# Attention loads issued one step ahead, and the work of its first and last steps reordered

## The chip, the cores and the metric

The program runs on one core of a Trainium2 chip. The core's engines run side by side and meet at semaphores: TensorE (PE, its weight loads PEld), VectorE (DVE), ScalarE (ACT), GpSimd (POOL) and SyncE (SP), which here only issues DMAs. The metric is the device time of one execution in microseconds (us). Before the change it is 852.72 us, the median of three runs (851.76, 852.72 and 856.30).

## The reference

Three layers follow one another; everything is float32. The first is a gated linear attention over 4 sequences, 8 heads, 768 tokens and 40 channels a head, with a state per head and a stabiliser m:

```python
m_new = np.maximum(f_gate[:, :, t] + m, i_gate[:, :, t])
f_stab = np.exp(f_gate[:, :, t] + m - m_new)
i_stab = np.exp(i_gate[:, :, t] - m_new)
C = f_stab * C + i_stab * outer(v_t, k_t);  n = f_stab * n + i_stab * k_t
y_t = sigmoid(o_gate_t) * (C @ q_t) / max(|n . q_t|, 1)
```

Its 3072 tokens of 320 numbers go through a mixture of 8 experts, each token through the expert with its greatest logit (`relu(x @ w1[e]) @ w2[e]`, with F = 1024, times two gates), and then through a gated layer of width 1536 behind a root-mean-square norm.

## The kernel before, in words

**Attention** runs in NT = 24 steps. Step n handles sequence b = n % 4 and its chunk c = n // 4 of 128 tokens. A step's inputs are four loads by SP into buffers kept per sequence: `qk_sb` (queries and keys), `kv_tok` (keys and values by token), `og_tok` (output gates), and, from the second chunk on, `carry`, the factors by which the state of the chunk before fades. Carry rows, `bias_key` and `bias_query` come from a DRAM table, `gate_rows`, that the kernel itself writes, one chunk c at a time: `rows_store(c)` writes it, and `group_rows(c)` waits until it has landed and loads the key rows. Each engine's instructions stand in the order in which the code is written; nothing moves them. A buffer is protected by counting semaphores.

In pass i of the loop PE does `scores(i+1)` (L1532), `bias(i+2)` (L1523), `gate_turn(i+1)` (L1510), `head_columns(i-1)` (L1556), `attend(i)` (L1571 with the old state, L1580 with the chunk's own tokens) and `increments(i)` (L1545). ACT does `gate_copy(i+1)` (L819), `weights(i+2)` (L797), `gates(i+2)` (L805, reads `og_tok`), `fade(i)` (L790, reads `carry`) and `double_tail(i-2)` (L829). DVE does `gated_heads(i-1)` (zT, L1047), `update(i-1)` (state, L1066, needs the fade), `probs(i+1)` (L1053) and the division of step i-1 (`floor` to `head_sum`, L1075 to L1097). POOL does `carried(i+1)` (qa, L681), masks and the indirect store of finished tokens (`scatter`, L691).

SP's order sets when loads start. In before's loop pass n it issues `query_rows(n+1)`, `carry_rows(n)`, which waits for the fade of step n-4, `loads(n)` and `gate_load(n)`, and at n % 4 == 2 also the row store and the waiting key rows of the chunk after next.

**Routing and experts.** After each group of four steps DVE chooses an expert per token (`choose`), its row in `x_by_expert` (`rank_*`) and its factor (`gate_end`); then POOL can scatter the group. Two expert tiles of 256 tokens are picked early (`pick_expert`, `pick_rows`). `x_load(0)` waits for the scatters of groups 0 to 3, `x_load(1)` for group 4, `x_load(2)` for group 5. A tile then needs `x_turn` (L1607), `x_low` and `w1_low` on DVE (the low parts of its inputs and of half of w1; L1167 and L1169, L1176 and L1179), two matmul stages (L1615, L1688 to L1690), and so on for 19 tiles, then the last layer. The DVE also computes the tables that name the expert and the row of tiles 2 and up, between the work of tiles 0 and 1.

Of the kernel before, what the change touches and what calls it, by code (L numbers as in the profile page):

```python
# [32 lines left out]
P = 128  # L33
# [49 lines left out]
def build(nc, qk, tok, o_tok, ig, fg, wg, wog, w1, w2, wgv, wou, rms_g, out):  # L83
    with ExitStack() as ctx:
# [170 lines left out]
        rows_scanned = sem("rows_scanned")  # L255
        row_exp = sem("row_exp")
# [119 lines left out]
        def _(sp):  # L376
# [3 lines left out]
            def loads(n):  # L380
                c, b = divmod(n, B)
                i = b * NC + c
                if c == 0:
                    sp.wait_ge(qk_cleared, n + 1)
                else:
                    sp.wait_ge(chunk_done, n - B + 1)
                for r in range(2):
                    sp.dma_start(qk_sb[b][64 * r:64 * r + D].rearrange("p w a t -> p (w a t)"),  # L388
                                 qk[i * 2 * D + r * D:i * 2 * D + (r + 1) * D, :]).then_inc(qk_in[b], 16)
                wait(sp, update_ready, n - B + 1)  # L390
                sp.dma_start(kv_tok[b][:], tok[i * P:(i + 1) * P, :]).then_inc(tok_in[b], 16)

# [41 lines left out]
            gate_load(0)  # L434
            rows_store(0)
            group_rows(0)
            query_rows(0)
            loads(1)
            gate_load(1)
            for n in range(1, B):  # L440
                query_rows(n)
            loads(2)
            gate_load(2)
            loads(3)
            gate_load(3)
# [5 lines left out]
            for n in range(B, NT):  # L451
                if n + 1 < NT:
                    query_rows(n + 1)
                carry_rows(n)
                loads(n)
                gate_load(n)
                if n % B == 2 and n // B + 1 < NC:
                    rows_store(n // B + 1)
                    group_rows(n // B + 1)
# [302 lines left out]
        def _(act):  # L762
# [13 lines left out]

            def selected(b):
                nc.scalar.activation(bias_query[b][:], select[:].unsqueeze(2).to_broadcast([P, H, P]), ACT.Copy).then_inc(select_copied, 1)
# [80 lines left out]
            key_rows(0)  # L859
            first_high()  # L860
            route_loads()
            gates(0)
            selected(1)
            gate_copy(0)
            key_rows(1)
            for h in range(2):
                weights(0, h)
            later_high()
            carry_exp(1)
# [3 lines left out]
            selected(2)  # L873
            selected(3)

            for i in range(NT):
                if i + 1 < NT:
                    gate_copy(i + 1)
                if i % B == 3 and i >= B:
                    gate_exp(i // B - 1)  # L880
                if i + 2 < NT:
                    weights(i + 2, 0)
                    weights(i + 2, 1)
                    gates(i + 2)
                if i + 2 < NC:
                    carry_exp(i + 2)
                if B <= i < NT - B:
                    fade(i)
# [108 lines left out]
        def _(dve):  # L997
# [243 lines left out]
            row(dve.memset(later_keep[:], 1.0))  # L1241
            row(dve.memset(later_drop[:], 0.0))
            rsettle()
            row(dve.memset(later_keep[:, :, 0:1], 0.0))
            row(dve.memset(later_drop[:, :, 0:1], NEG))
            rsettle()
# [11 lines left out]
            for i in range(NT + 1):  # L1258
# [11 lines left out]
                if i % B == 3 and c >= 1:  # L1270
                    rank_choose(c - 1)
                    rank_sum(c - 1)
                    rank_index(c - 1)
                if i == NT - 1:
                    pick_rows(1)
                    w1_low(0, 0)
                if i == NT:
                    x_low(0, TE)
                if i + 1 < NT:
# [9 lines left out]
                if i % B == 3 and c >= 1:  # L1289
                    gate_end(c - 1)  # L1290
                if i == NT - B - 2:
# [3 lines left out]
                if i == NT - 2:  # L1295
                    pick_expert(1)
            choose(NC - 1)
            gate_begin(NC - 1)
            w1_low(0, 1)
# [490 lines left out]
```

## Time and profile before

| | |
|---|---|
| three runs | 851.76, 852.72, 856.30 us |
| profiled execution, its own time | 854.48 us |
| its span, first to last instruction | 852.7 us |
| PE busy; PEld | 806.8 us (95%); 731.9 us (86%) |
| DVE; ACT; POOL | 517.1 (61%); 388.3 (46%); 143.5 (17%) |
| DMA | 115.68 MB, mean 136 GB/s |
| mean granted TensorE clock | 0.963 of full speed |

The span leaves out 1.78 us that the execution's own time has around it. The busy shares are means over three stages; attention fills about the first 167 us, and the experts start in its last steps. The page's slices show the clock below full speed in the first eight slices of 21.3 us, and later at 0.9 or above. A row of a timeline gives an instruction's start and length; the bracket behind it gives the idle time of its engine just before and what ended that.

### The profile page before, as it was taken

The page shows a single profiled execution, that of the slowest core. Times are in us where ns is not written, and L with a number is a line of the kernel's source. Part 1 is how long each engine was busy: PE and PEld are TensorE (multiplying, and loading weights), DVE is VectorE, ACT ScalarE, POOL GpSimd, SP SyncE. Part 2 cuts the span into 40 slices and gives each one's busy share as a digit, 9 for nine tenths or more (in the row PEclk, how much of TensorE's full clock was granted, in tenths as well). Part 3 has the DMA queues.
Part 4 walks back from the last instruction along what each step waited for, and adds up shares of the span by engine and source line. Part 5 has one row for each costly group of instructions (what it writes and reads, how often), then busy time and mean ns, then how long its engine had stood idle before and what let it go on. Part 6 is the DMA issues. An engine that isn't in the chain of part 4 may idle for free.

```text
span 852.7 us, 17718 instructions
## 1 busy us (share of the span) xinstructions
PE 806.8 (95%) x5941; PEld 731.9 (86%) x5941; DVE 517.1 (61%) x1069; ACT 388.3 (46%) x761; POOL 143.5 (17%) x209
## 2 busy tenths in 40 slices
PE   6899898788999999999989999999999999999994
PEld 3678787688999999999988898888888888888884
DVE  7468777898886877878764353354354354354331
ACT  5345544356777777787752323322323233233221
POOL 6346756430000000000000001001001001001001
PEclk8789989789999999999999999999999999999998
DMA  3766778997999899899921002001000100100000
GB/s 104 182 188 197 211 194 232 316 276 246 299 292 276 259 289 284 251 280 294 304 72 38 1 1 69 1 2 37 31 0 31 37 0 31 37 0 31 1 1 31
DMA packets 74587, 115.68 MB, mean 136 GB/s; under 512 B 10904, under 2 KB 43192, under 8 KB 74536
## 3 DMA queue, kind: packets, MB, share of 16 engines
q1 hardware_dynamic: 71128, 106.34, 42.3%
q0 software_dynamic: 2688, 8.68, 2.9%
q8 instruction: 27, 0.44, 0.2%
q14 instruction: 24, 0.20, 0.1%
q10 hardware_dynamic: 720, 0.02, 0.0%
HBM read 97.18 MB, written 17.83 MB: 135 GB/s over the span
## 4 chain that ended last, share of the span: by engine, by line
PE 72%; DMA 8%; SPq 6%; DVE 6%; issue 4%; ACT 2%; POOL 1%; DVEq 0%; POOLq 0%; ACTq 0%
PE psum L1615 41%; PE psum L1738 5%; PE psum L1737 5%; PE psum L1736 5%; PE psum L1688 3%; PE psum L1690 3%; PE psum L1689 3%; DMA gate_rows<-later_parts 3%; DMA w_raw<-w 2%; DMA og_tok<-o_tok 2%; PE psum L1556 1%; PE psum L1715 1%; PE psum L1580 1%; SPq L405 1%; SPq L388 1%
## 5 line engine op out<-in xcount | busy, mean ns | idle before, releaser
L1471 DVE TENSOR_TENSOR gated_lo<-gated,gated_hi 128x512 fp32r<-128x512 f32 x72 | 49.9, 692 | 182.2 <-ACT gated_hi L959 182.2
L954 ACT ACTIVATE sigm_sb<-psum 128x512 f32<-128x512 f32 x72 | 43.1, 598 | 249.6 <-PE psum L1615 249.6
L1615 PE MATMUL psum<-nT_hi,w_gv_hi 128*128 128x512 f32 x432 | 122.2, 391 | 1.8 <-DVE nT_lo L1458 1.8
L1615 PE MATMUL psum<-nT_lo,w_gv_hi 128*128 128x512 f32 x432 | 121.9, 390 | 0.0
L1615 PEld LDWEIGHTS psum<-nT_lo,w_gv_hi 128*128 128x128 f32 x432 | 81.1, 188 | 17.8
L1615 PEld LDWEIGHTS psum<-nT_hi,w_gv_hi 128*128 128x128 f32 x432 | 78.6, 188 | 14.4 <-issue 2.1
L1736 PE MATMUL psum<-w_out_hi,gated_hi 128*128 128x320 f32 x288 | 89.1, 309 | 0.0
L1738 PE MATMUL psum<-w_out_hi,gated_lo 128*128 128x320 f32 x288 | 89.0, 309 | 0.0
L1737 PE MATMUL psum<-w_out_lo,gated_hi 128*128 128x320 f32 x288 | 88.9, 309 | 0.0
L1615 PE MATMUL psum<-nT_hi,w_gv_lo 128*128 128x512 f32 x288 | 88.7, 389 | 0.0
L753 POOL DMA_INDIRECT out<-out_rows,slot_idx x24 | 23.1, 963 | 387.8 <-ACT out_rows L968 382.3
L1615 PE MATMUL psum<-xT_hi,first_hi 128*128 128x256 f32 (+1 forms) x456 | 78.5, 281 | 2.9 <-DVE first_hi L1179 2.6
L1688 PE MATMUL psum<-second_hi,hT_hi 128*128 128x320 f32 x248 | 78.5, 317 | 2.2 <-DVE hT_lo L1192 2.1
L1615 PE MATMUL psum<-xT_lo,first_hi 128*128 128x256 f32 (+1 forms) x456 | 78.6, 281 | 0.0
L1690 PE MATMUL psum<-second_hi,hT_lo 128*128 128x320 f32 x248 | 76.6, 309 | 0.0
L1689 PE MATMUL psum<-second_lo,hT_hi 128*128 128x320 f32 x248 | 76.5, 309 | 0.0
L849 ACT ACTIVATE second_hi<-w_raw 128x640 fp32r<-128x640 f32 x76 | 54.0, 735 | 32.2 <-PE psum L1690 29.5
L1615 PEld LDWEIGHTS psum<-xT_hi,first_hi 128*128 128x128 f32 x456 | 65.7, 193 | 3.4 <-DVE first_hi L1179 2.8
L843 ACT ACTIVATE first_hi<-w_raw 128x1536 fp32r<-128x1536 f32 x38 | 61.3, 1614 | 15.9 <-DMA w_raw<-w 15.9
L1186 DVE TENSOR_TENSOR second_lo<-w_raw,second_hi 128x640 fp32r<-128x640 f32 x76 | 59.5, 823 | 10.7 <-ACT second_hi L849 9.9
L1615 PEld LDWEIGHTS psum<-xT_lo,first_hi 128*128 128x128 f32 x456 | 65.1, 193 | 0.0
L1615 PEld LDWEIGHTS psum<-nT_hi,w_gv_lo 128*128 128x128 f32 x288 | 54.1, 188 | 11.5
(240 smaller groups left out, 1559.2 us busy)
## 6 DMA issues: line engine op xcount, KB each, us to landing
w_raw<-w SPq DMA_DIRECT2D x38, 640.0 KB, 6.4
w_raw<-w SPq DMA_DIRECT2D x38, 512.0 KB, 4.5
w_raw<-w SPq DMA_DIRECT2D x76, 128.0 KB, 4.8
kv_tok<-tok SPq DMA_DIRECT2D x24, 324.0 KB, 5.5
qk_sb<-qk SPq DMA_DIRECT2D x48, 160.0 KB
x_tile<-x_by_expert SPq DMA_DIRECT2D x12, 386.0 KB, 3.3
y_sorted<-y_tile SPq DMA_DIRECT2D x12, 323.0 KB, 5.2
og_tok<-o_tok SPq DMA_DIRECT2D x24, 160.0 KB, 5.9
```

The costliest lines, as they stand in the source:

```text
L843: nc.scalar.activation(first_hi[:, :, c].rearrange("p k (a q) -> p k a q", a=2), by_parity(w1_raw[:, :, c]), ACT.Copy).then_inc(w1_hi, 1)
L849: nc.scalar.activation(second_hi[:, 2 * r:2 * r + 2], w2_raw[:, 2 * r:2 * r + 2], ACT.Copy).then_inc(w2_hi, 1)
L954: nc.scalar.activation(sigm_sb[f % 2][:], bank[2 * (f % 2)][:], ACT.Sigmoid).then_inc(sig_ready, 1)
L1186: dve.tensor_tensor(second_lo[:, f], w2_raw[:, f], second_hi[:, f].bitcast(F32), ALU.subtract).then_inc(w2_lo, 1)
L1471: dve.tensor_tensor(gated_lo[f % 4][:], gated[f % 2][:], gated_hi[f % 4][:].bitcast(F32), ALU.subtract).then_inc(hv_lo, 1)
L1615: m = mm(dst, w, x, start=(n == 0), stop=(n == len(terms) - 1))
L1688: mm(o, hT_hi[:, r, c], second_hi[:, f], start=(f == 0), stop=False)
L1689: mm(o, hT_hi[:, r, c], second_lo[:, f], start=False, stop=False)
L1690: m = mm(o, hT_lo[:, r, c], second_hi[:, f], start=False, stop=(f == NF1 - 1))
L1736: mm(o, gated_hi[f % 4][:, c], w_out_hi[:, f], start=(f == 0), stop=False)
L1737: mm(o, gated_hi[f % 4][:, c], w_out_lo[:, f], start=False, stop=False)
L1738: m = mm(o, gated_lo[f % 4][:, c], w_out_hi[:, f], start=False, stop=(f == NF2 - 1))
```

## The change

SP: `loads` is split into `qk_load`, which now waits for the scores of step n-4 (and, from the third chunk on, its `carried`) instead of its attend, and `tok_load`. In pass n SP issues query rows, q and k, and gates of step n+1, then the tokens and the carry rows of step n. ACT fades at the start of a pass, not near its end. The scan's reset patterns (`later_keep`, `later_drop`) are written by ACT (`resets`), not DVE; route loads and `later_high` stand later in ACT's first steps. At the end, the choice of tile 1's expert moves from the DVE's pass 22 to pass 23, and group 4's row indices and factors, tile 0's first `w1_low` and tile 1's row move from pass 23 to pass 24 or behind it.

```diff
+            def qk_load(n):
                 c, b = divmod(n, B)
                 i = b * NC + c
                 if c == 0:
                     sp.wait_ge(qk_cleared, n + 1)
                 else:
-                    sp.wait_ge(chunk_done, n - B + 1)
+                    sp.wait_ge(scores_ready, 2 * (n - B + 1))
+                    wait(sp, qa_ready, n - 2 * B + 1)
                 for r in range(2):
                     sp.dma_start(qk_sb[b][64 * r:64 * r + D].rearrange("p w a t -> p (w a t)"),
                                  qk[i * 2 * D + r * D:i * 2 * D + (r + 1) * D, :]).then_inc(qk_in[b], 16)
+
+            def tok_load(n):
+                c, b = divmod(n, B)
+                i = b * NC + c
+                wait(sp, chunk_done, n - B + 1)
                 wait(sp, update_ready, n - B + 1)
                 sp.dma_start(kv_tok[b][:], tok[i * P:(i + 1) * P, :]).then_inc(tok_in[b], 16)
...
             loads(0)
             gate_load(0)
+            loads(1)
+            gate_load(1)
             rows_store(0)
             group_rows(0)
             query_rows(0)
-            loads(1)
-            gate_load(1)
-            for n in range(1, B):
+            query_rows(1)
+            for n in (2, 3):
+                loads(n)
+                gate_load(n)
                 query_rows(n)
-            loads(2)
-            gate_load(2)
-            loads(3)
-            gate_load(3)
+            qk_load(B)
+            gate_load(B)
             rows_store(1)
...
             for n in range(B, NT):
                 if n + 1 < NT:
                     query_rows(n + 1)
+                    qk_load(n + 1)
+                    gate_load(n + 1)
+                tok_load(n)
                 carry_rows(n)
-                loads(n)
-                gate_load(n)
                 if n % B == 2 and n // B + 1 < NC:
...
+            def resets():
+                nothing = ident[0:BH, 0:1].unsqueeze(2)
+                for t, value, at in ((later_keep, 1.0, 0.0), (later_drop, 0.0, NEG)):
+                    nc.scalar.activation(t[:, :, 1:P], nothing.to_broadcast([BH, NL, P - 1]), ACT.Copy, scale=0.0, bias=value).then_inc(resets_made, 1)
+                    nc.scalar.activation(t[:, :, 0:1], nothing.to_broadcast([BH, NL, 1]), ACT.Copy, scale=0.0, bias=at).then_inc(resets_made, 1)
...
             for i in range(NT):
+                if B <= i < NT - B:
+                    fade(i)
                 if i + 1 < NT:
                     gate_copy(i + 1)
...
-                    gates(i + 2)
                 if i + 2 < NC:
                     carry_exp(i + 2)
-                if B <= i < NT - B:
-                    fade(i)
+                if i + 2 < NT:
+                    gates(i + 2)
...
-            row(dve.memset(later_keep[:], 1.0))
-            row(dve.memset(later_drop[:], 0.0))
-            rsettle()
-            row(dve.memset(later_keep[:, :, 0:1], 0.0))
-            row(dve.memset(later_drop[:, :, 0:1], NEG))
-            rsettle()
+            dve.wait_ge(resets_made, 4)
             later_scan()
...
-                if i % B == 3 and c >= 1:
-                    rank_choose(c - 1)
-                    rank_sum(c - 1)
-                    rank_index(c - 1)
+                if (i % B == 3 and c >= 1 and i < NT - 1) or i == NT:
+                    rank_choose(NC - 2 if i == NT else c - 1)
+                    rank_sum(NC - 2 if i == NT else c - 1)
+                    rank_index(NC - 2 if i == NT else c - 1)
                 if i == NT - 1:
-                    pick_rows(1)
-                    w1_low(0, 0)
+                    pick_expert(1)
                 if i == NT:
                     x_low(0, TE)
+                    w1_low(0, 0)
...
-                if i % B == 3 and c >= 1:
+                if i % B == 3 and c >= 1 and i < NT - 1:
                     gate_end(c - 1)
+                if i == NT:
+                    gate_end(NC - 2)
...
-                if i == NT - 2:
-                    pick_expert(1)
             choose(NC - 1)
             gate_begin(NC - 1)
+            pick_rows(1)
             w1_low(0, 1)
```

SP's queue around the store of the third chunk's rows, before (the digit behind a buffer is the sequence; `carry3` to `og_tok3` are step 7's):

```order
L420 DMA gate_rows<-later_parts 32x5x128
L430 DMA bias_key0<-gate_rows 8x4x128 x2
L413 DMA bias_query0<-gate_rows 2x1024
L405 DMA carry3<-gate_rows 64x4x128
L405 DMA carry3<-gate_rows 40x4x128
L388 DMA qk_sb3<-qk 40x1024 x2
L391 DMA kv_tok3<-tok 128x648
L397 DMA og_tok3<-o_tok 128x320
```

And in the changed kernel:

```order
L390 DMA qk_sb3<-qk 40x1024 x2
L408 DMA og_tok3<-o_tok 128x320
L398 DMA kv_tok2<-tok 128x648
L416 DMA carry2<-gate_rows 64x4x128
L416 DMA carry2<-gate_rows 40x4x128
L431 DMA gate_rows<-later_parts 32x5x128
L441 DMA bias_key0<-gate_rows 8x4x128 x2
L424 DMA bias_query0<-gate_rows 2x1024
L390 DMA qk_sb0<-qk 40x1024 x2
L408 DMA og_tok0<-o_tok 128x320
L398 DMA kv_tok3<-tok 128x648
L416 DMA carry3<-gate_rows 64x4x128
```

Step 7's q, k and gates now stand ahead of the store and of the wait in front of `bias_key0`; its tokens and carry still stand behind it, with step 8's q, k and gates between.

ACT's first steps, before, from the work on step 0's weights to the pass of step 0:

```order
L797 ACTIVATE exp_weight0<-psum 128x512 x2
L770 ACTIVATE later_parts<-later_g 32x640
L771 ACTIVATE later_parts<-later_mu 32x640
L774 ACTIVATE later_parts<-later_mu,row_start 32x128
L805 ACTIVATE og_pad1<-og_tok1 128x4x2x40
L797 ACTIVATE exp_weight1<-psum 128x512 x2
L778 ACTIVATE bias_query2<-select 128x1024
L778 ACTIVATE bias_query3<-select 128x1024
```

In the changed kernel, from step 1's gates on (step 0's weights and `bias_query2` stand just ahead):

```order
L824 ACTIVATE og_pad1<-og_tok1 128x4x2x40
L816 ACTIVATE exp_weight1<-psum 128x512 x2
L797 ACTIVATE bias_query3<-select 128x1024
L800 ACTIVATE bias_key1<-key_tail 128x512
L783 ACTIVATE later_parts<-later_g 32x640
L784 ACTIVATE later_parts<-later_mu 32x640
L787 ACTIVATE later_parts<-later_mu,row_start 32x128
L832 DMA head_out<-wg 40x2x8 x2
L832 DMA head_out<-wog 40x2x8 x2
L832 DMA head_out<-wg 40x2x8 x2
L832 DMA head_out<-wog 40x2x8 x2
L838 ACTIVATE gate1<-psum 105x512
```

Behind step 1's weights there now come the last selection, the second key rows, the high parts and the issue of the eight route loads (`head_out`; before, they stood ahead of step 0's gates), all ahead of `gate1`, the first instruction of pass 0.

DVE at the end of attention, before, from step 22's zT on:

```order
L1047 TENSOR_TENSOR zT<-psum,gate 105x512 [waits gate_ready,head_ready,chunk_done,pick_step]
L1152 TENSOR_TENSOR rank_own<-rank_at,all_onehot 128x32 [waits ranks_read]
L1157 TENSOR_REDUCE all_rows<-rank_own 128x4 [waits route_step]
L1161 CAST x_row<-all_rows 128x4 [waits rows_kept]
L1221 TENSOR_TENSOR picking<-picking 128x8
L1222 TENSOR_REDUCE pick_value<-picking 128x1 [waits pick_step]
L1223 CAST pick_row<-pick_value 128x1 [waits pick_step]
L1224 SCALAR_TENSOR_TENSOR picking<-picking 128x8
L1227 TENSOR_TENSOR picking<-picking 128x8 [waits pick_step]
L1176 TENSOR_TENSOR first_lo<-w_raw,first_hi 128x2x512 [waits w1_hi,pick_step]
L1179 TENSOR_TENSOR first_hi<-w_raw,first_hi 64x512
L1075 TENSOR_SCALAR denom_floor<-psum 128x8 [waits y_ready,parts_ready,head_ready]
```

In the changed kernel, from step 23's zT on:

```order
L1068 TENSOR_TENSOR zT<-psum,gate 105x512 [waits head_ready,gate_ready,chunk_done]
L1173 TENSOR_TENSOR rank_own<-rank_at,all_onehot 128x32 [waits ranks_read]
L1178 TENSOR_REDUCE all_rows<-rank_own 128x4 [waits route_step]
L1182 CAST x_row<-all_rows 128x4 [waits rows_kept]
L1188 TENSOR_TENSOR xT_lo<-psum,xT_hi 128x512 [waits x_hi]
L1190 TENSOR_TENSOR xT_lo<-psum,xT_hi 128x256
L1197 TENSOR_TENSOR first_lo<-w_raw,first_hi 128x2x512 [waits w1_hi]
L1200 TENSOR_TENSOR first_hi<-w_raw,first_hi 64x512
L1096 TENSOR_SCALAR denom_floor<-psum 128x8 [waits y_ready,parts_ready,head_ready]
```

The ranks of group 4 and tile 0's `w1_low` (`first_lo`, `first_hi`) now stand a step later, `w1_low` behind tile 0's `x_low` (`xT_lo`); group 4's `gate_end`, which stood behind step 22's division, follows step 23's.

## Rows read from the trace of the kernel before

**Rows 1.** Windows of four attention steps each: length, busy time (instructions) per engine, clock, DMA
```profile
75.52:96.45 20.93, 20.31 (x321) 17.39 (x317) 18.90 (x59) 12.36 (x39) 17.19 (x22) 1.00 0.83 235
49.75:75.52 25.77, 23.37 (x321) 19.98 (x318) 19.03 (x59) 12.23 (x39) 12.78 (x16) 0.87 0.63 180
96.45:123.41 26.96, 23.35 (x321) 19.89 (x317) 18.96 (x59) 12.10 (x39) 16.89 (x21) 0.87 0.70 189
123.41:147.97 24.56, 22.01 (x323) 18.59 (x319) 19.92 (x66) 12.24 (x39) 15.69 (x19) 0.93 0.81 230
```

**Rows 2.** Timeline of PE: start, length, line, what ran, [idle before <- releaser]
```profile
22.47 1.94 PE L1580 MATMUL psum<-prob_T,kv_tok 128*41 128x128 f32 x16 [0.69 <-ACT gate L819]
...
29.77 1.08 PE L1580 MATMUL psum<-prob_T,kv_tok 128*41 128x128 f32 x16
...
34.15 1.08 PE L1580 MATMUL psum<-prob_T,kv_tok 128*41 128x128 f32 x16
...
43.83 1.94 PE L1580 MATMUL psum<-prob_T,kv_tok 128*41 128x128 f32 x16
...
49.75 1.08 PE L1580 MATMUL psum<-prob_T,kv_tok 128*41 128x128 f32 x16
```

**Rows 3.** Timeline of SP's queue at the store of chunk 2's rows
```profile
41.10 0.37 SPq L420 DMA_DIRECT2D gate_rows<-later_parts  x1
49.38 0.65 SPq L430 DMA_DIRECT2D bias_key<-gate_rows  x2
...
53.25 0.43 SPq L397 DMA_DIRECT2D og_tok<-o_tok  x1
```

**Rows 4.** Timeline of ACT just after it
```profile
57.71 0.47 ACT L805 ACTIVATE og_pad<-og_tok 128x320 f32<-128x320 f32 x1 [2.78 <-DMA og_tok<-o_tok]
```

**Rows 5.** Timeline of ACT in the first steps
```profile
8.75 0.47 ACT L805 ACTIVATE og_pad<-og_tok 128x320 f32<-128x320 f32 x1 [3.03 <-issue]
...
10.55 0.62 ACT L781 ACTIVATE bias_key<-key_tail 128x512 fp32r<-128x512 f32 x1
11.07 1.07 ACT L797 ACTIVATE exp_weight<-psum 128x512 f32<-128x512 f32 x2
14.10 0.74 ACT L770 ACTIVATE later_parts<-later_g 32x640 fp32r<-32x640 f32 x1 [1.95 <-DVE later_mu L1033]
...
16.98 1.98 ACT L778 ACTIVATE bias_query<-select 128x1024 fp32r<-128x1024 f32 x2
```

**Rows 6.** Chain that ended last, at the first tile
```profile
156.52 6.68 DMA x_by_expert<-y_tok,x_row
```

**Rows 7.** Timeline of PE at the first two tiles
```profile
168.36 1.51 PE L1607 MATMUL psum<-ident,x_tile 128*128 128x128 f32 x6 [1.48 <-DMA x_tile<-x_by_expert]
...
183.75 0.85 PE L1607 MATMUL psum<-ident,x_tile 128*128 128x128 f32 x6 [2.19 <-DMA x_tile<-x_by_expert]
...
197.95 0.61 PE L1615 MATMUL psum<-xT_hi,first_hi 128*128 128x256 f32 x3 [2.58 <-DVE first_hi L1179]
```

**Rows 8.** Timeline of DVE there
```profile
163.17 1.23 DVE L1176 TENSOR_TENSOR first_lo<-w_raw,first_hi 128x1024 fp32r<-128x1024 f32 x1
164.43 0.69 DVE L1179 TENSOR_TENSOR first_hi<-w_raw,first_hi 64x512 fp32r<-64x512 f32 x1
...
170.81 0.69 DVE L1167 TENSOR_TENSOR xT_lo<-psum,xT_hi 128x512 fp32r<-128x512 f32 x1 [2.54 <-ACT xT_hi L836]
...
173.10 0.38 DVE L1097 TENSOR_REDUCE all_logits<-logit_parts 128x16 f32<-128x128 f32 x1
...
179.62 0.17 DVE L1146 COPY by_expert<-psum 128x8 f32<-128x8 f32 x1 [0.21 <-PE psum L1597]
```

**Rows 9.** Timeline of POOL there
```profile
172.49 0.96 POOL L691 DMA_INDIRECT x_by_expert<-y_tok,x_row  x1 [0.30 <-issue]
```

**Rows 10.** Timeline of SP's queue there
```profile
180.36 0.40 SPq L467 DMA_DIRECT2D x_tile<-x_by_expert  x1
```

**Rows 11.** Window of the expert loop
```profile
200.00:300.00 100.00, 100.00 (x766) 99.83 (x765) 81.42 (x124) 75.39 (x128) 5.48 (x14) 0.99 0.94 289
```

More of the change, by code:

```diff
@@ L255, in build @@
         rows_scanned = sem("rows_scanned")
+        resets_made = sem("resets_made")
         row_exp = sem("row_exp")
@@ L378, in _ @@
             sp.dma_start(row_f[:].rearrange("r c t -> r (c t)"), fg).then_inc(rows_in, 16)
-            def loads(n):
+            def qk_load(n):
                 c, b = divmod(n, B)
@@ L389, in loads @@
                                  qk[i * 2 * D + r * D:i * 2 * D + (r + 1) * D, :]).then_inc(qk_in[b], 16)
+            def tok_load(n):
+                c, b = divmod(n, B)
+                i = b * NC + c
+                wait(sp, chunk_done, n - B + 1)
                 wait(sp, update_ready, n - B + 1)
                 sp.dma_start(kv_tok[b][:], tok[i * P:(i + 1) * P, :]).then_inc(tok_in[b], 16)
+            def loads(n):
+                qk_load(n)
+                tok_load(n)
             def gate_load(n):
@@ L453, in _ @@
                     query_rows(n + 1)
+                    qk_load(n + 1)
+                    gate_load(n + 1)
+                tok_load(n)
                 carry_rows(n)
-                loads(n)
-                gate_load(n)
                 if n % B == 2 and n // B + 1 < NC:
@@ L859, in _ @@
             key_rows(0)
+            resets()
             first_high()
-            route_loads()
+            selected(1)
             gates(0)
-            selected(1)
             gate_copy(0)
-            key_rows(1)
             for h in range(2):
                 weights(0, h)
-            later_high()
-            carry_exp(1)
+            selected(2)
             gates(1)
@@ L872, in _ @@
                 weights(1, h)
-            selected(2)
             selected(3)
+            key_rows(1)
+            later_high()
+            carry_exp(1)
+            route_loads()
             for i in range(NT):
+                if B <= i < NT - B:
+                    fade(i)
                 if i + 1 < NT:
```

## The prediction

> **What bounds the kernel now.** I read the windows first, then the timelines engine by engine, then the chain of waits. From 200 us on PE is busy without a gap (100.00 of 100 us), beside DMA at 0.94 [rows 11]. So whatever shifts the start of the expert loop shifts the end by as much, and only attention and the first two tiles can gain or lose time.
>
> In attention the reader should compare four stretches of four steps each, cut where `attend` starts. One, from 75.52 to 96.45, takes 20.93 us with PE busy 20.31 and the clock at full speed: the step's own pace. The same work takes 25.77, 26.96 and 24.56 us in the other three, with the clock at 0.87 to 0.93 [rows 1]. The first steps are uneven too: from `attend(0)` the steps take 7.30, 4.38, 9.68 and 5.92 us, and after an idle time the same sixteen matmuls take 1.94 instead of 1.08 us, about the ratio of the two clock levels [rows 2].
>
> The reason shows on SP. The store of chunk 2's rows is issued at 41.10, and SP stands until 49.38 before it can load the key rows. Step 7's gates, queued behind, go out at 53.25 [rows 3]. ACT idles 2.78 us for them and works on them at 57.71 [rows 5], and the fade stood behind them on ACT, the state's update behind the fade, PE's next ranks behind the update. The gates took 4.46 us from issue to use.
>
> **SP's order and the fade.** With the change step n+1's q, k and gates are issued before the store and its wait, so the late transfer of the rows above is no longer late. What still stands behind the wait are tokens and carry of step n+1 and the gates of step n+2. From the key rows to the gates' issue SP needed 53.68 - 49.38 = 4.3 us for a whole pass [rows 3]. `tok_load(n)` goes out when step n-4 is finished; step n's carry and the store follow within some 2 us. With the longest wait seen, 8.28 us from the store's issue, the next pass ends 2 + 8.3 + 4.3 = 14.6 us after that release, and its last transfer, the carry, lands 4.5 us later, at 19. With the mean wait (26.6 / 5 = 5.3 [rows 4]) it lands at 16. POOL first wants it three steps of 5.2 after the release, at 15.7, and PE wants POOL's product about a step later, at 21. So it fits, with 2 to 5 us to spare. The four fades move into ACT's idle time before `gate_copy`; ACT is busy only 12.36 of 20.93 us in the stretch at full pace [rows 1], so that costs nothing. If the carry were not there, the fade would now stop `gate_copy`, and with it PE, which is the rival below. DMA runs at 0.83 in that stretch already, so the faster pace is one that it has been seen to feed.
>
> So I let all three slow stretches run at 20.93: 25.77 + 26.96 + 24.56 - 3 x 20.93 = 14.5 us gained. Bounds: nothing gained if another transfer is late by as much; 16 if the full-pace stretch itself shortens by half a microsecond in each.
>
> In the first chunk the same wait goes: 9.68 becomes 4.38, as the step before it, and 5.92 becomes a fourth of 20.93, 5.2, since the clock stays up. Gain 5.3 + 0.7 = 6.0 us, bounds 3 and 7. The 7.30 of the first step stays; PE comes to it from an idle time either way.
>
> **ACT's first steps.** The route loads no longer stand ahead of step 0's gates, where their issue kept ACT 3.03 us [rows 6]; but PE's warm-up and step 0's key rows are not earlier, so step 0's weights stay near 11.07. From there to `gate1` ACT had 18.96 - 11.07 = 7.89 us, 1.95 of them waiting for the scan. Now the wait is covered by work moved ahead of it, and 0.62 for the second key rows and 3.03 for the route loads come in [rows 6]: 7.89 - 1.95 + 0.62 + 3.03 = 9.6, so ACT is free at 20.7. `gate1` needed 0.65 before `attend(0)` could start (its 0.69 wait ended so [rows 2]), so 21.3 to 21.5 instead of 22.47. Gain 1.0 us, bounds from a loss of 1 (high parts late on DVE) to a gain of 2. The scan's patterns cost ACT two instructions of at most 0.74 each [rows 6] and two tiny ones, where it otherwise waits for the first scan, and save DVE its four memsets; what that gives is inside the 1.0.
>
> The Trainium skill, in "DMA: Bandwidth & Descriptors", section "Issuing engines are not separate DMA queues", says that spreading issues over engines saves only the sequencer's time, which is usually small beside the transfer. By that rule eight small loads on ACT would cost next to nothing, and `attend(0)` would come 3 us earlier still, for a sum of -19.9. The 3.03 us that ACT stood there [rows 6] speak against it, and I go by the row.
>
> **The last steps.** Here the change costs. Tile 0's x still waits for group 3's scatters, and is turned at 168.36 [rows 7]; nothing in the change moves that against the steps before it. (PE gets to step 23's attend sooner, since the choice of an expert no longer stands before step 22's zT, and then waits for x.) All times from here are on the clock of before, to be shifted by the gain above.
>
> DVE used to do `w1_low(0,0)` (1.23 + 0.69 us) and group 4's `gate_end` ahead of x, when it had time: it waited 2.54 us for x at 170.81 [rows 8]. Now `w1_low` follows x, and `gate_end` follows step 23's division. Between x at 170.81 and the reading of group 5's ranks at 179.62 DVE was busy nearly throughout; into it come 1.92 for `w1_low`, and five small instructions each for `gate_end` and `pick_rows`, at 0.17 to 0.2 each. That is 3.7 us.
>
> Group 4's scatters wait for `gate_end`. It ends now at 173.48 (end of the division before) + 1.92 + 0.9 = 176.3 [rows 8]. The four scatters follow at 0.96 + 0.30 us each, the last going out at 180.1, where it was 172.49 [rows 9]. SP issued tile 1's x 7.87 us after that [rows 10], so now at 188.0, and PE turned it 3.39 us after [rows 7], so at 191.4: 7.6 later. PE then has 2.58 us of slack, its wait for `w1_low(1,1)` at 197.95 [rows 7], behind which DVE stands, itself 3.7 late. So the loop starts 5.0 later if the scatters land as slowly as before, and 3.7 later if they land at once. Since zero stores no longer fill the queues then, I take 4.6. Bounds 2.5 and 7.6.
>
> The Trainium skill's "DMA: Bandwidth & Descriptors", section "Anatomy of one DMA", fits a transfer started by GpSimd as about 2.0 us plus its bytes at 436 GB/s. By that estimate (0.2 MB a scatter, 2.5 us) tile 1's x would come over 4 us sooner, DVE alone would bound, and this term would be 3.7, the sum -17.8. The rows show 6.9, from the last scatter's end at 173.45 to the load that waited for it, with other transfers in flight [rows 9, 10].
>
> **Sum:** -14.5 - 6.0 - 1.0 + 4.6 = -16.9 us. The span goes from 852.7 to 835.8, the profiled execution from 854.48 to 837.6. That execution is 1.76 above the median of the three runs, so against the median: 852.72 - 16.9 = 835.8 us.
>
> **Rivals.** (1) SP's queue becomes the bound. A pass with its key rows took it 4.3 us [rows 3]; without them some 3.5, so four of them with a wait of 8.28 cost 22 to 23 us, more than 20.93. For it: two stretches would then be late again. Against it: the mean wait is 5.3 [rows 4], and each pass starts with two to three steps in hand. If a third to a half of the 20.5 us stays, 843 to 846.
>
> (2) The tail costs less: x for tile 1 comes early enough to leave the DVE's 2 to 3.7 us, and the first chunk's steps gain a little more; 831 to 833.
>
> (3) Slower: carry, now stored last, takes the place of the gates. In each chunk its rows stand behind the store's wait plus a pass; POOL's qa and the fade wait for them, and the fade now holds `gate_copy`. It decides from where the carry lands over 21 us after the release worked out above, that is from a wait of some 10.5 us, where 8.28 was the longest [rows 3]. Then the 20.5 us stay, the first steps give 1.0 and the tail costs 5.0 with its scatters as slow as before: 852.7 + 4.0, 857.
>
> (4) The attention's gain is lost up to the tail, because x for tile 0 (weights, zero stores and scatters share the queues) lands later by what attention saves: 849 to 857, about no change. Against: these transfers start only when SP leaves attention, so they move with it.
>
> **How the numbers follow.** The forecast has 0.64, own range 830 to 842; rival 1 has 0.15, rival 2 0.10, rival 3 0.05, rival 4 0.06. The range of 829 to 846 holds the first three with what their bounds leave. A difference of 0.5%, 4.3 us, is about what a measurement of this kernel can tell. Faster by more: 0.64 + 0.15 + 0.10 = 0.89 and 0.01 of rival 4, 0.90; within: 0.05; slower: 0.05.
>
> **What would show it.** Right: no ACT wait for `og_tok` longer than 1 us; four steps of 20.9 us throughout, the clock at full speed; `attend(0)` near 21.4; group 4's first scatter behind step 23's division, and x for tile 1 turned some 23 us after tile 0's instead of 15.4. Wrong: SP's queue waiting on the store while ACT waits for carry at the fade; a step still at 8 to 10 us; PE idle for `x_tile` as before, with the loop's start less than 10 us earlier than 183.75.

## The result and the profile after

The changed kernel takes 848.55 us (median of ten runs, 847.02 to 856.76) where the kernel before took 854.74 beside it (ten runs); the ratio is 0.9929, 95% interval 0.9903 to 0.9955. It is faster by about 6 us; the forecast was 835.8, with a range of 829 to 846.

Three references of the forecast point at the wrong rows: its [rows 5] on ACT's 2.78 us are rows 4 above, its [rows 6] on ACT's first steps are rows 5, and the mean wait for which it names [rows 4] stands in no group of rows above but in this row of SP's waits in the kernel before (from 0 to 215 us: total, times, longest):

```profile
SPq L430 <- DMA gate_rows<-later_parts: 26.6, 5, 7.8
```

The profiled execution of the changed kernel is its slowest run, 856.76 us: between 400 and 440 us its clock was granted at 0.79, which falls in the expert loop, far from the change. A second profiled execution (847.42 us, span 845.6) has no such dip. I take the steps from the first and the sums from the second.

What the change was to mend is mended: ACT hardly waits for the gates any more. These are the waits from 0 to 215 us, first two lines of before, then those of after:

```profile
POOL qa L681 <- PE psum L1580: 17.5, 10, 3.6
...
ACT og_pad L805 <- DMA og_tok<-o_tok: 20.7, 11, 5.6
```

```profile
SPq L441 <- DMA gate_rows<-later_parts: 33.7, 5, 9.1
...
POOL qa L694 <- issue: 21.2, 10, 4.6
...
POOL qa L694 <- DMA carry<-gate_rows: 6.7, 4, 3.9
...
ACT og_pad L824 <- DMA og_tok<-o_tok: 1.1, 3, 0.5
```

But SP's stand for the store of a group's rows has grown. POOL's qa, which before mostly waited for PE, now stands 6.7 us for the carry and 21.2 us where the view names no releaser ("issue"). I read most of the latter as waits for the carry too: the 4.55 us of that kind below lie behind a carry that had just been issued. Four steps of attention at a time, as in [rows 1], after:

```profile
43.74:65.19 21.45, 20.20 (x321) 17.38 (x317) 19.64 (x59) 11.97 (x39) 11.51 (x15) 1.00 0.75 196
65.19:87.32 22.13, 20.43 (x322) 17.43 (x318) 20.28 (x59) 12.01 (x39) 15.67 (x20) 1.00 0.84 215
87.32:109.22 21.90, 20.23 (x321) 17.43 (x317) 19.73 (x59) 11.75 (x38) 16.59 (x20) 1.00 0.80 223
109.22:134.58 25.36, 20.51 (x323) 17.59 (x319) 22.91 (x71) 13.25 (x38) 16.15 (x19) 1.00 0.79 213
```

In this profile the clock stays up, PE's own work is the same 20.2 to 20.5 us, and yet no stretch reaches 20.93. SP's queue of the changed kernel shows the reason (answers to [rows 3]; L431 is the store, L441 the key rows, L424 the first issue of a pass):

```profile
60.54 0.33 SPq L431 DMA_DIRECT2D gate_rows<-later_parts  x1
67.50 0.62 SPq L441 DMA_DIRECT2D bias_key<-gate_rows  x2
68.17 0.25 SPq L424 DMA_DIRECT2D bias_query<-gate_rows  x1
...
71.39 0.38 SPq L424 DMA_DIRECT2D bias_query<-gate_rows  x1
...
77.95 0.28 SPq L424 DMA_DIRECT2D bias_query<-gate_rows  x1
...
81.86 0.43 SPq L431 DMA_DIRECT2D gate_rows<-later_parts  x1
91.48 0.61 SPq L441 DMA_DIRECT2D bias_key<-gate_rows  x2
...
105.86 0.33 SPq L431 DMA_DIRECT2D gate_rows<-later_parts  x1
114.99 0.62 SPq L441 DMA_DIRECT2D bias_key<-gate_rows  x2
...
118.06 1.20 SPq L416 DMA_DIRECT2D carry<-gate_rows  x2
119.32 0.27 SPq L424 DMA_DIRECT2D bias_query<-gate_rows  x1
```

Between two stores SP issues pass after pass without a pause, most in 3.2 to 3.3 us, the longest here in 3.9, and then it is 7.0 to 9.6 us from a store's issue to the key rows. Key rows to key rows is 91.48 - 67.50 = 24.0 and 114.99 - 91.48 = 23.5 us for four steps. I take SP as the bound: PE can't be faster than that for long. The experiments test it. Where it bites is seen 5 us behind the third of these waits. POOL is free at 118.76 + 0.75 and stands for step 19's carry, issued at 118.06; PE stands for the bias rows issued at 119.32, and then for POOL. First POOL's timeline, then PE's:

```profile
118.76 0.75 POOL L686 TENSOR_TENSOR v_weighted<-kv_tok,exp_weight 128x328 f32<-128x328 f32 x1
124.06 1.28 POOL L694 TENSOR_TENSOR qa<-qk_sb,carry 104x512 f32<-104x512 f32 x1 [4.55 <-issue]
...
126.53 1.23 POOL L676 TENSOR_SCALAR_AFFINE_SELECT prob_T<-prob_T 128x512 f32<-128x512 f32 x2
```

```profile
124.32 0.74 PE L1540 MATMUL psum<-bias_query,bias_key 128*128 128x512 f32 x2 [1.26 <-DMA bias_query<-gate_rows]
...
127.91 1.07 PE L1597 MATMUL psum<-prob_T,kv_tok 128*41 128x128 f32 x16 [0.96 <-POOL prob_T L676]
```

In the first chunk the long step is gone, as worked out. The 9.68 of [rows 2] is 4.38 here; the 7.30 of the first step, which was to stay, is 8.11 (5.81 in the second profile):

```profile
21.89 1.93 PE L1597 MATMUL psum<-prob_T,kv_tok 128*41 128x128 f32 x16 [0.69 <-ACT gate L838]
30.00 1.08 PE L1597 MATMUL psum<-prob_T,kv_tok 128*41 128x128 f32 x16
34.39 1.08 PE L1597 MATMUL psum<-prob_T,kv_tok 128*41 128x128 f32 x16
38.77 1.08 PE L1597 MATMUL psum<-prob_T,kv_tok 128*41 128x128 f32 x16
43.74 1.08 PE L1597 MATMUL psum<-prob_T,kv_tok 128*41 128x128 f32 x16
```

In the last steps attention's lead shrinks. PE, DVE, POOL and SP at the first tiles, each an answer to [rows 7 to 10]:

```profile
158.09 1.51 PE L1624 MATMUL psum<-ident,x_tile 128*128 128x128 f32 x6 [8.23 <-DMA x_tile<-x_by_expert]
...
177.63 1.52 PE L1624 MATMUL psum<-ident,x_tile 128*128 128x128 f32 x6 [2.87 <-DMA x_tile<-x_by_expert]
...
195.59 0.82 PE L1624 MATMUL psum<-ident,x_tile 128*128 128x128 f32 x6
```

```profile
160.55 0.69 DVE L1188 TENSOR_TENSOR xT_lo<-psum,xT_hi 128x512 fp32r<-128x512 f32 x1 [8.82 <-ACT xT_hi L855]
```

```profile
166.95 1.01 POOL L704 DMA_INDIRECT x_by_expert<-y_tok,x_row  x1 [18.85 <-DVE y_tok L1162]
...
170.85 1.27 POOL L704 DMA_INDIRECT x_by_expert<-y_tok,x_row  x1 [0.30 <-issue]
```

```profile
174.18 0.40 SPq L480 DMA_DIRECT2D x_tile<-x_by_expert  x1
```

`attend(20)` came 13.4 us sooner, tile 0's turn 10.3 sooner (PE stood 8.23 us for it), tile 1's 6.1, tile 2's 7.8. DVE stands 8.82 us at tile 0's x with `w1_low(0,0)`, step 23's division and group 4's `gate_end` behind it; so group 4's last scatter goes out at 170.85, only 1.6 us sooner than in [rows 9].

From tile 2's turn to the end all but two of the profiled executions take 649 to 652 us (the two, with the clock below full speed between 400 and 500 us, take 659), so three parts of the span hold the whole difference (starts of `attend` and of the third `x_turn` in PE's timelines, us):

| profiled execution | to attend(4) | attend(4) to (20) | attend(20) to third x_turn | from there | span |
|---|---|---|---|---|---|
| before | 49.75 | 98.22 | 55.38 | 649.3 | 852.7 |
| changed, second profile | 40.38 | 95.50 | 60.57 | 649.1 | 845.6 |
| changed, first profile | 43.74 | 90.84 | 61.01 | 659.4 (clock dip) | 855.0 |

In the second profile attention had a stretch, 63.80 to 85.36, with the clock at 0.84, hence its 95.50. The two profiles show how far single steps differ between executions; their `attend(20)` lie 1.3 us apart.

### The profile page after: what moved, and what is told of

It reads as the page before. It is cut to its first block, busy times and chain, and to the rows that moved or that the text cites. A ratio compares the mean times of both kernels' runs of the same rounds, so it can differ in the third digit from the quotient of the medians.

```text
span 855.0 us, 17754 instructions
## 1 busy us (share of the span) xinstructions
PE 808.1 (95%) x5941; PEld 735.3 (86%) x5941; DVE 520.4 (61%) x1065; ACT 390.3 (46%) x765; POOL 139.6 (16%) x209
## 4 chain that ended last, share of the span: by engine, by line
PE 81%; DMA 7%; issue 3%; DVE 3%; ACT 2%; SPq 2%; POOL 1%; DVEq 0%; POOLq 0%; ACTq 0%
PE psum L1632 45%; PE psum L1755 5%; PE psum L1754 5%; PE psum L1753 5%; PE psum L1705 4%; PE psum L1707 4%; PE psum L1706 4%; DMA carry<-gate_rows 2%; PE psum L1549 2%; PE psum L1624 1%; PE psum L1597 1%; DMA x_by_expert<-y_tok,x_row 1%; DMA x_tile<-x_by_expert 1%; DMA gate_rows<-later_parts 1%; PE psum L1573 1%
## 5 line engine op out<-in xcount | busy, mean ns | idle before, releaser
L1632 PE MATMUL psum<-xT_hi,first_hi 128*128 128x256 f32 (+1 forms) x456 | 80.5, 287 | 3.9 <-DVE first_hi L1200 3.9
L1632 PE MATMUL psum<-xT_lo,first_hi 128*128 128x256 f32 (+1 forms) x456 | 80.5, 287 | 0.0
L1632 PEld LDWEIGHTS psum<-xT_hi,first_hi 128*128 128x128 f32 x456 | 67.6, 198 | 4.3 <-issue 2.5
L1632 PEld LDWEIGHTS psum<-xT_lo,first_hi 128*128 128x128 f32 x456 | 67.2, 199 | 0.0
```

The lines of the kernel that those rows point to most:

```text
L1632: m = mm(dst, w, x, start=(n == 0), stop=(n == len(terms) - 1))
```

## The experiments

The theory from here on: SP's stand between a group's store and its key rows bounds attention, before and after. After, it does so because SP has no time left. Before, SP stands another 19.9 us in 10 waits for ACT's fade, so it has time, but what is queued behind the store's wait comes late. Rivals: the carry's place at the end of SP's order, the fade's place on ACT, DVE's last steps, or DMA and DVE at their limit.

**The changed kernel again** (no edit).

> The changed kernel once more, on the chip of the runs beside it, so that they can be held against it, and for an execution in which the clock doesn't dip at 400 to 440 us. Ratio to the kernel before 0.993 (its ten runs), 848 us; attend(4) to attend(20) about 91 us, x_turn(0) near 158 us.

Measured: 847.56 us, ratio 0.9909 (0.9879 to 0.9939). SP's wait is 35.5 us in 5. As expected, but for 95.50 us from attend(4) to attend(20); tile 0's turn is at 159.80.

**Rows stored two passes earlier.**

```diff
+                if n % B == 0 and n // B + 1 < NC:
+                    rows_store(n // B + 1)
                 if n % B == 2 and n // B + 1 < NC:
-                    rows_store(n // B + 1)
                     group_rows(n // B + 1)
```

> The changed kernel with one edit: SP stores a group's rows two passes earlier (pass 0 of the group instead of pass 2); the key rows stay where they are. Theory 1, SP is the bound: in the changed kernel SP issues some 3.3 us of transfers per pass and then stands 6.6 to 9.6 us before each group's key rows (45.12 - 37.85, 67.50 - 60.87, 91.48 - 82.29, 114.99 - 106.19), so a group can't be shorter than about 13.3 + 0.6 + 9 = 23 us; with the store's round trip covered the wait falls from 33.7 us in 5 to under 8, attend(4) to attend(20) comes down from 90.84 to 83 to 86 us, and the time to 841 to 844 us. Theory 2, the transfers as such or DVE (busy 22.9 of 25 us from 50 to 125 us) are the bound: the wait falls, attend(4) to attend(20) stays at 89 to 92 us, the time at 847 to 849 us.

Measured: 839.94 us, ratio 0.9839 (0.9801 to 0.9878), 7.6 us below the changed kernel. SP's wait is gone, and attention's middle stretches run at the pace that the forecast took for all (waits from 0 to 215 us, then windows of four steps):

```profile
SPq L441 <- DMA gate_rows<-later_parts: 1.6, 1, 1.6
```

```profile
42.25:65.17 22.92, 20.79 (x321) 17.90 (x318) 19.45 (x59) 12.09 (x39) 14.70 (x18) 1.00 0.89 225
65.17:86.25 21.08, 20.32 (x321) 17.40 (x318) 19.54 (x59) 11.97 (x39) 16.93 (x21) 1.00 0.89 248
86.25:107.19 20.94, 20.35 (x321) 17.39 (x318) 18.95 (x59) 11.97 (x39) 16.98 (x21) 1.00 0.90 246
107.19:130.40 23.21, 20.57 (x322) 17.34 (x318) 21.80 (x66) 11.11 (x35) 16.72 (x21) 1.00 0.77 218
```

The same transfers, issued in another order, and DMA's share in the two middle stretches rises from 0.84 and 0.80 to 0.89 and 0.90: there neither DMA nor DVE was the limit. Theory 1 stands. Its 88.15 us missed the 83 to 86 expected (the first and last stretch keep 2 us each), its time came out below the 841 to 844. Against the second profile of the changed kernel attend(4) to attend(20) is 7.4 us shorter, against the first, in which the clock never fell there, 2.7; why the last steps are shorter too (57.87 us from attend(20) to the third x_turn) is open.

**VectorE's last steps as before** (the three hunks of the diff on DVE's `rank_*`, `gate_end`, `pick_*` and `w1_low(0, 0)` undone).

> The changed kernel with VectorE's order of the last steps as before: ranks and gate_end of group 4 and w1_low(0, 0) at steps 23 and 24 as they were. The forecast put the new order at +4.6 us. Theory 1, that holds or is too low: 841 to 844 us, x_turn(0) to x_turn(1) back from 19.5 to 15 to 16 us, the first scatter of group 4 more than 5 us earlier. Theory 2, the end is set by tile 0's transfers whatever VectorE does: 847 to 849 us. Theory 3, the new order is what brought x_turn(0) forward: slower than 850 us.

Measured: 848.41 us, ratio 0.9922 (0.9900 to 0.9944): no difference in the time, as in theory 2, but not by its cause. In the profile tile 1's turn comes 14.1 us after tile 0's, as in theory 1, and PE then stands 3.7 us, until 190.30, for the `first_hi` that DVE's `w1_low` makes. From attend(20) to the third x_turn it is 57.94 us instead of 60.57, and attend(20) came 1.7 us later.

**SP's loop alone, on the kernel before** (`qk_load`, `tok_load` and the loop of the change, `qk_load(B)` and `gate_load(B)` ahead of the loop; nothing else).

> The kernel before with SP's loop alone changed: q, k and gates issued a pass ahead, the carry's transfers last; all other engines and SP's order up to pass 4 as before. Theory 1, this is where the stretches gained their 7.4 us: attend(4) to attend(20) falls from 98.2 to 90 to 92 us, and the time to 846 to 849 us, as the rest of the change (first chunk -6, tail +) about cancels. Theory 2, the fade's place on ACT is needed for it too: attend(4) to attend(20) 94 to 98 us, 850 to 855 us. Rival, the carry that is now last: slower than 857 us.

Measured: 851.94 us, ratio 0.9964 (0.9942 to 0.9986). The look-ahead by itself is worth about 3 us by the ratio (1 to 5 by its interval), of the 14.5 forecast. attend(4) to attend(20) is 95.92 us, and SP stands 36.4 us in 5, where before it was 26.6. The stretches gained only 2.3 us, the first chunk 3.9. Both numbers lie in theory 2's ranges, but its cause, the fade's place on ACT, falls with the run on ACT's loop below; the grown stand is what is left.

**Carry first** (in the changed kernel's loop `carry_rows(n)` ahead of `query_rows(n + 1)`).

> The changed kernel with the carry's transfers put ahead of the step's q, k and gate loads and kv_tok on SP (in the changed kernel they come last). Theory 1, the bound is SP's stand before the key rows (35.5 us in 5 in the second profile of the changed kernel), and the carry is merely the first that is late behind it: the carry's waits on POOL fall (6.9 us in 3 there), something else waits instead, attention ends within 2 us of 149.5 to 154 us, time 845 to 849 us. Theory 2, rival 3 of the forecast: the carry's place itself costs what is missing of the forecast gain: time 841 to 844 us.

Measured: 848.12 us, ratio 0.9896 (0.9865 to 0.9927). The place of the carry costs nothing that can be seen; SP stands 37.1 us in 5. Against the second profile of the changed kernel qa's waits fall from 26.0 us in 12 to 6.3 in 7 ("issue") and from 6.9 in 3 to 5.1 in 4 (carry), and ACT waits for the gates again, 7.2 us in 6 instead of 0.4 in 1: something else is late. Theory 1, and rival 3 of the forecast falls.

**ACT's loop as before** (fade last, gates ahead of `carry_exp`).

> The changed kernel with ScalarE's loop in the order of before: fade at the end of a step, gates ahead of carry_exp. Theory 1, with SP the bound, where fade stands makes no difference: 846 to 849 us, ratio to the kernel before as that of the changed kernel (0.991) within 0.3%. Theory 2, fade first is what frees the carry's buffer for SP (it waits for state_faded) and so part of the gain: 850 to 854 us.

Measured: 847.85 us, ratio 0.9893 (0.9859 to 0.9927). No difference, theory 1.

**Rows stored two passes earlier, on the kernel before** (the edit shown above, and nothing of the change).

> The kernel before with one edit: SP stores a group's rows at pass 0 of the group instead of pass 2, the key rows stay. There the wait for the store was 26.6 us in 5. Theory 1, the gates' lateness in the three slow stretches was this wait too (they are issued behind it): attention ends 5 to 9 us earlier and the time is 846 to 851 us, as much as the whole change gave. Theory 2, it was the loads' wait for the end of a pass (chunk_done) that made the gates late, and only issuing them ahead helps: 853 to 857 us.

Measured: 843.89 us, ratio 0.9849 (0.9816 to 0.9882), below the 846 to 851 of theory 1, and attend(23) comes 12.3 us sooner (152.66 instead of 164.95), not 5 to 9: theory 1, and more than it asked. One line moved gives 1.5%, more than the whole change (0.7 to 0.9%), with gates, fade and carry where they always stood. SP's wait and the two middle windows:

```profile
SPq L430 <- DMA gate_rows<-later_parts: 6.3, 1, 6.3
```

```profile
72.40:93.23 20.83, 20.21 (x321) 17.39 (x317) 18.88 (x59) 11.96 (x39) 16.55 (x21) 1.00 0.87 253
93.23:114.06 20.83, 20.21 (x321) 17.38 (x318) 18.77 (x59) 12.36 (x39) 16.82 (x21) 1.00 0.89 235
```

**The last choice early** (rows stored early; PE: `head_columns(23)` and `ranks(5)` before `x_turn(0)`; DVE: division of step 23, choice, ranks and `gate_end` of group 5 before `x_low(0)`; ACT: tails and `gate_exp(5)` before `x_high(0)`).

> The changed kernel with rows stored early, and the last steps in another order: PE does head_columns(23) and the ranks of group 5 before x_turn(0); VectorE does head_sum(23), gate_end(4), the choice, ranks and gate_end of group 5 before x_low(0) and w1_low(0, 0); ScalarE the doubled tails and gate_exp(5) before x_high(0). In the run with rows stored early VectorE stood 6.2 us at x_low(0) (until 153.25) with all of this queued behind it, and the first scatter of group 4 waited 17.3 us, until 159.66. Theory 1, that wait is what the tail lost: first scatter of group 4 near 150 to 152, x_turn(1) from 170.4 to 165 to 168, x_turn(2) from 188.3 to 182 to 185, time 834 to 837 us (the run with rows stored early: 839.9). Theory 2, tile 1 and 2 are bound by PE's own work on tile 0 and by the tables that VectorE makes for tile 2: within 1.5 us of 839.9. Rival, tile 0's x_low is now later: slower than 841 us.

Measured: 843.88 us, ratio 0.9837 (0.9801 to 0.9873). Theory 1 falls. The ratio is that of the run with early rows alone (0.9839), as in theory 2; the median, taken on another chip, lies where the rival has it, so between these two the times don't decide. In its profile tile 0 starts later, since the clock was at its lower level from 140 on (granted 0.50) and PE stood for the choice ahead of x; tile 1's turn, at 172.39, waits for nothing, but tile 2's x is loaded only at 188.06, after the tables that DVE ends at 185.73 + 0.18, and turned at 194.38. PE was busy 6.26 of the 10 us from 180.

**Rows stored one pass earlier** (`n % B == 1` instead of 0).

> The changed kernel with a group's rows stored one pass earlier (pass 1 of the group) and the key rows at pass 2 as they are: half the dose of the run that stored two passes earlier. One pass of SP's issues (3.3 us) then stands between store and key rows. Theory 1, the time follows SP's wait: from 35.5 us in 5 the wait falls to some 12 to 20 us, and the time lies between the changed kernel (847.6) and the run two passes earlier (839.9): 842 to 845 us. Theory 2, it is not the wait but the traffic that the store meets: 846 to 849 us.

Measured: 840.75 us, ratio 0.9833 (0.9800 to 0.9866). SP still stands:

```profile
SPq L441 <- DMA gate_rows<-later_parts: 16.8, 5, 5.8
```

But the time is that of no wait at all (840.11 for two passes earlier on the same chip, below). So not each microsecond of the stand counts. My reading, which no further run tests, is that only what goes beyond the slack of a group counts: four passes of 3.3 and 0.6 for the key rows leave about 7 of 20.93 us, and 5.8, the longest wait here, fits. The expectation missed that. (In the profile attend(4) to attend(20) is 90.27 us; one stretch, 62.82 to 88.35, has the clock at 0.87.)

**Rows early and VectorE's last steps as before.**

> Rows stored two passes earlier and VectorE's last steps in the order of before. From attend(23) to x_turn(2) the kernel before with early rows took 38.4 us, the changed kernel with early rows 43.7 us. Theory 1, these 5 us are the order of VectorE's last steps (forecast: 4.6): 834 to 837 us, x_turn(2) 38 to 40 us after attend(23). Theory 2, the order moves the work from one side of attend(23) to the other, as in the run without early rows (848.4 against 847.6): 838.5 to 841.5 us.

Measured: 837.71 us, ratio 0.9822 (0.9787 to 0.9856), the lowest of all. In the profile 53.53 us from attend(20) to the third x_turn, against 57.87 and 56.75 in the two profiles of the run with DVE's new order. The medians differ by 2.4 us (837.71 against 840.11, below), inside their intervals: the traces speak for theory 1, the times don't settle it.

**Rows early and SP's loop as before** (no look-ahead, carry first).

> The changed kernel with rows stored two passes earlier and SP's loop otherwise as before: carry first, q, k, kv_tok and gates of a pass together and not ahead. Theory 1, the look-ahead on which the forecast put its 14.5 us is worth nothing once the store's wait is gone: within 1.5 us of the run with look-ahead and early rows (839.9; attend(4) to attend(20) 88.2 there, 86.5 in the kernel before with early rows). Theory 2, it still brings the gates in time: 842 to 846 us.

Measured: 840.24 us, ratio 0.9853 (0.9821 to 0.9885); attend(4) to attend(20) 86.73 us. The store's wait is gone here too (1.4 us in 1), and then the look-ahead is worth nothing that can be seen. Theory 1.

**Rows stored two passes earlier, once more.**

> The run with rows stored two passes earlier once more, to stand beside the three others on one chip: 839 to 842 us, ratio to the kernel before 0.984.

Measured: 840.11 us, ratio 0.9842 (0.9810 to 0.9873), as the first time.

## Why the forecast was wrong, point by point

**The step that failed** is "So it fits, with 2 to 5 us to spare", and with it "so I let all three slow stretches run at 20.93": of 14.5 us came 7.4 in one profile and 2.7 in the other. The gates were late because SP stood for the store; the forecast saw that and took the gates from behind the wait, but not the wait from SP. It worked out when the carry lands behind the longest wait, counted from the release of step n-4: 2 + 8.3 + 4.3 + 4.5, 19 us. Here is the same sum at the store of 105.86. It stands in pass 18, so step 14 released it, at 99.30 + 1.07 = 100.4. From there it was 5.5 us to the store, 9.1 to the key rows, 4.3 to the end of the carry's issue, and 4.8 to its use at 124.06: 23.7. PE first used POOL's product at 126.30, 25.9 us after the release, where the forecast had 21, and then stood for POOL's mask until 127.91.

Two terms were too small, and the first by more. "Follow within some 2 us" took it that SP stands ready when a step is released. But SP was still at the passes before: it began pass 18 only at 102.55 and reached its tokens at 104.08. PE, then SP:

```profile
99.30 1.07 PE L1597 MATMUL psum<-prob_T,kv_tok 128*41 128x128 f32 x16
```

```profile
102.55 0.28 SPq L424 DMA_DIRECT2D bias_query<-gate_rows  x1
...
104.08 0.39 SPq L398 DMA_DIRECT2D kv_tok<-tok  x1
```

The second term is the wait, for which the forecast took the 8.28 and the mean of 5.3 of the kernel before; the mean is 6.7 to 7.1 now, and 9.1 to 9.9 at the longest. What the runs showed in place of "it fits": four passes of 3.3, the key rows and that wait take SP 23.5 to 24.0 us a group, more than 20.93, so it cannot keep the pace. With the wait covered the middle stretches take 20.9 to 21.1, and the kernel 840 us.

The look-ahead lengthens the wait. The rows of DMA issues show the median time from issue to landing, before, after, and with rows stored early:

```profile
gate_rows<-later_parts SPq DMA_DIRECT2D x5, 80.0 KB, 5.7
```

```profile
gate_rows<-later_parts SPq DMA_DIRECT2D x5, 80.0 KB, 7.6
```

```profile
gate_rows<-later_parts SPq DMA_DIRECT2D x5, 80.0 KB, 9.9
```

Two pairs of kernels differ in SP's order alone: 5.7 before against 7.4 with the look-ahead added, and, with rows early, 6.7 without it against 9.6 and 9.9 with it. The last row is the longest and that of a fast kernel: it matters only whether somebody stands for it. The Trainium skill, "DMA: Bandwidth & Descriptors", section "Queues, rings and completion order", says that each DMA engine takes one issuing engine's descriptors in the order of its ring. These rows go with that, if more is queued ahead of the small store where SP issues without a pause; no run shows how much was.

**Rival 1** was the right one, SP's queue as the bound. It had 0.15 and 843 to 846; "four of them with a wait of 8.28 cost 22 to 23 us" against 23.5 and 24.0 measured. It was set aside by the mean wait of before, as if the change left the wait alone, and by the "two to three steps in hand" that SP, at 5.5 us behind a release, did not have. Its time was still some 2.5 us too low.

**First chunk**, -6.0: attend(4) came 6.0 us sooner in one profile, 9.4 in the other, 7.0 forecast with ACT's first steps. Right, and in part the look-ahead's (3.9 with SP's loop alone). The size has some luck in it, since the first step, which was to stay at 7.30, took 8.11 and 5.81.

**ACT's first steps**, -1.0: attend(0) at 21.89 and 20.84, forecast 21.4. Right in size, but by luck. ACT was not what bound this part: before, it was done at 18.96 and stood 2.86 us for PE. After, step 0's weights start at 13.16, not near 11.07 (PE had stood 3.02 us for step 0's bias rows), and ACT's own work runs beside the issue of the route loads (16.77 to 20.08), for which the forecast had added 3.03; it ends at 20.40 and stands for PE again. One line of before, then two of after:

```profile
21.82 0.60 ACT L819 ACTIVATE gate<-psum 105x512 f32<-105x512 f32 x1 [2.86 <-PE psum L1510]
```

```profile
13.16 1.09 ACT L816 ACTIVATE exp_weight<-psum 128x512 f32<-128x512 f32 x2 [2.90 <-PE psum L1540]
...
21.24 0.60 ACT L838 ACTIVATE gate<-psum 105x512 f32<-105x512 f32 x1 [0.85 <-PE psum L1527]
```

Over all profiles attend(0) lies at 20.77 to 22.91 with the new first steps (eleven) and at 22.04 to 22.47 with the old (three), so a gain of 1 us is hardly clear of the spread. The fade's place costs and gives nothing, as said.

**The last steps**, +4.6: attend(20) to the third x_turn grew by 5.2 and 5.6. The sum is right by luck. Tile 0's turn did not keep its distance (rival 4 in small): 3.1 and 3.5 us of the lead went there, which the forecast had at nothing. Behind tile 0's turn, where its terms lie, the way to tile 2's grew by only 2.5 and 1.7 us, and tile 1's turn came 19.5 us after tile 0's, not 23. Tile 1's x was loaded 174.18 - 172.12 = 2.1 us after the last scatter's end, not 6.9 as in [rows 9, 10]. By the Trainium skill's fit ("DMA: Bandwidth & Descriptors", "Anatomy of one DMA") the estimate was 2.5; the trace is near it, with 2.1 us from the scatter's end and 3.3 from its start. DMA's share was 0.35 from 171 to 174 us here and 1.10 before, so I read the 6.9 as queueing; no run separates it. How much of the 5 us is DVE's order is open: the profiles say 2.6 to 4.3, the times between -0.9 and 2.4.

**The sum** in the terms of the table: -7.0 - 14.5 + 4.6 forecast, -9.4 - 2.7 + 5.2 in the second profile. With SP's stand taken away the same change gives -7.5 - 10.1 + 2.5 in its first profile, and 840 us.

## What to carry to other kernels

Before moving work out from behind a wait, ask whether the waiting queue itself has the time: add up its issues and its stands over one period and hold them against the period of the engine that should bound. A store that is read back is best issued early enough that its landing is covered, and waited for late (here one pass early did as well as two); that one line was worth more here than the reordering of three engines. And a wait's length isn't a constant of the trace: the new order of the loads alone lengthened it here.

## What the runs showed of the hardware

The store of 80 KB took 5.7 to 9.9 us at the median to land, with the same transfers in another order around it.

The clock fell in attention in some executions and not in others of the same kernel. In the second profile PE was busy 0.51 of 3 us and then ran at the lower level (granted 0.50, 1.2 GHz) for some 6 to 7 us; in the first it kept 1.00 throughout those stretches. Two windows of the second profile:

```profile
70.00:73.00 3.00, 0.51 (x14) 0.42 (x10) 2.48 (x9) 1.28 (x6) 2.05 (x3) 1.00 0.86 242
...
76.00:79.00 3.00, 3.00 (x27) 2.50 (x25) 1.32 (x6) 2.53 (x8) 2.34 (x3) 0.50 1.02 234
```

So a single stretch of four steps differs by up to 5 us between two profiles (attend(8) to attend(12): 22.13 in the first, 91.14 - 63.80 = 27.34 in the second), while the medians of the kernel agree within 1.0 us (848.55 and 847.56). Five of the six profiles that have the look-ahead and the late store show one stretch of four steps, of 24.1 to 28.9 us, at a granted clock of 0.82 to 0.93; the changed kernel's first profile is the one that has none. Of the seven profiles with the store one or two passes earlier three show one, at 0.87 to 0.93.
